# Rotated block order, one set of normalised taps in SBUF, and GpSimd taking half a product in the opening of a three-stage kernel

## The edit

The blocks are worked in the order 2, 3, ..., 15, 0, 1: the taps are laid into SBUF in that order, and loads and stores of x and out use `steps_of(b)`. The first block's window now lies wholly in its own partition and comes in two transfers: six rows, then the four at the far end. The eight shifted transfers and the two zeroings at the start are gone; the blocks that need a halo of another partition come last, and GpSimd zeroes the two rows before them. Later windows come in three transfers in place of one. VectorE writes one set of normalised taps, `taps0`, in SBUF, and both engines multiply by it; GpSimd no longer normalises for itself. Half of the heads of the product of tap 1 goes to GpSimd, as its third product, once TensorE has turned the product of tap 4, whose buffer it is written to.

```diff
+    ROTATE = 2
+    FIRST_ROWS = 4
+    def steps_of(b):
+        return (b + ROTATE) % BLOCKS * STEPS
-        pool_taps = hidden[:, 1, 0:TAPS].rearrange("p (c k) -> p c k", k=K)
+        taps0 = hidden[:, 1, 0:TAPS].rearrange("p (c k) -> p c k", k=K)
+        near_heads, far_heads = slice(0, HEADS // 2), slice(HEADS // 2, HEADS)
...
 SyncE
-                sp.dma_start(window[:, HALO * D:WIN * D], x_by_p[:, 0:STEPS * D]).then_inc(s_window0, 16)
-                for e in range(B):
-                    sp.dma_start(*halo_part(e, halo_rows[0], HALO // 2)).then_inc(s_halo_near, 16)
-                for e in range(B):
-                    sp.dma_start(*halo_part(e, halo_rows[0], 0)).then_inc(s_halo_far, 16)
+                sp.dma_start(window[:, FIRST_ROWS * D:WIN * D], x_by_p[:, (at - HALO + FIRST_ROWS) * D:(at + STEPS) * D]
+                             ).then_inc(s_window0, 16)
+                sp.dma_start(window[:, 0:FIRST_ROWS * D], x_by_p[:, (at - HALO) * D:(at - HALO + FIRST_ROWS) * D]
+                             ).then_inc(s_halo0, 16)
...
 GpSimd
+            def product0(j, dst, heads=slice(0, HEADS)):
+                return nc.gpsimd.tensor_tensor(
+                    dst[:, :].rearrange("p (c g) -> p c g", g=G)[:, heads, :],
+                    window[:, j * D:(j + STEPS) * D].rearrange("p (c g) -> p c g", g=G)[:, heads, :],
+                    taps0[:, heads, j:j + 1].to_broadcast([P, heads.stop - heads.start, G]), ALU.mult)
-            pool.wait_ge(s_norm0, 2)
-            nc.gpsimd.tensor_tensor(pool_taps, exps0,
-                                    denom[:, :].unsqueeze(2).to_broadcast([P, HEADS, K]), ALU.mult).then_inc(s_pool_taps, 1)
-            pool.wait_ge(s_pool_taps, 1)
+            pool.wait_ge(s_norm0, 3)
             pool.wait_ge(s_window0, 16)
-            pool.wait_ge(s_halo_near, 2 * B * 16)
-            pool.wait_ge(s_halo_zero, 2)
             product0(5, prod_even).then_inc(s_pool_set, 1)
-            pool.wait_ge(s_halo_far, 2 * B * 16)
+            pool.wait_ge(s_halo0, 16)
             product0(2, in_turned).then_inc(s_pool_set, 1)
+            pool.wait_ge(s_turned0, 2)
+            product0(1, prod_odd, far_heads).then_inc(s_pool_set, 1)
...
 VectorE
-                zt = taps_in_banks(up_pair[1])
-                nc.vector.tensor_tensor(zt, exps0.rearrange("p (a h) k -> p a h k", a=2),
-                                        denom[:, :].rearrange("p (a h) -> p a h", a=2).unsqueeze(3).to_broadcast(
-                                            [P, 2, HEADS // 2, K]), ALU.mult).then_inc(s_norm0, 1)
+                nc.vector.tensor_tensor(taps0, exps0, denom[:, :].unsqueeze(2).to_broadcast([P, HEADS, K]), ALU.mult
+                                        ).then_inc(s_norm0, 1)
                 dve.wait_ge(s_norm0, 3)
-                def product0(j, dst):
-                    return nc.vector.tensor_tensor(dst, by_step_pair(window[:, j * D:(j + STEPS) * D]),
-                                                   zt[:, :, :, j:j + 1].to_broadcast([P, 2, HEADS // 2, G]), ALU.mult)
+                def product0(j, dst, heads=slice(0, HEADS)):
+                    return nc.vector.tensor_tensor(
+                        by_head(dst[:, :])[:, heads, :], by_head(window[:, j * D:(j + STEPS) * D])[:, heads, :],
+                        taps0[:, heads, j:j + 1].to_broadcast([P, heads.stop - heads.start, G]), ALU.mult)
                 dve.wait_ge(s_window0, 16)
                 product0(6, six).then_inc(s_set0, 1)
-                dve.wait_ge(s_halo_near, 2 * B * 16)
-                dve.wait_ge(s_halo_zero, 2)
                 product0(4, four).then_inc(s_set0, 1)
+                dve.wait_ge(s_halo0, 16)
                 product0(3, three).then_inc(s_set0, 1)
-                dve.wait_ge(s_halo_far, 2 * B * 16)
                 dve.wait_ge(s_turned0, 1)
                 product0(0, six).then_inc(s_set0, 1)
                 dve.wait_ge(s_turned0, 2)
-                for a in range(2):
-                    nc.vector.tensor_tensor(four[:, a], by_step_pair(window[:, D:(1 + STEPS) * D])[:, a],
-                                            zt[:, a, :, 1:2].to_broadcast([P, HEADS // 2, G]), ALU.mult).then_inc(s_set0, 1)
+                product0(1, four, near_heads).then_inc(s_set0, 1)
...
 TensorE, turn_products0
-                pe.wait_ge(s_set0, 6)
+                pe.wait_ge(s_pool_set, 3)
                 add_turned(prod_odd, main, main_banks(0), False, True, far_steps).then_inc(s_in_main, 1)
```

More of the change, by code:

```diff
@@ L72, in swiglu_hardswish_kernel @@
     taps_by_p = taps_in.rearrange("b s h k -> (b s) (h k)").rearrange("(p t) c -> p (t c)", p=P)
+    ROTATE = 2
+    FIRST_ROWS = 4
+    LANDINGS = 3
+    def steps_of(b):
+        return (b + ROTATE) % BLOCKS * STEPS
     PARTS = 4
@@ L224, in swiglu_hardswish_kernel @@
         s_window0 = sem("s_window0")
-        s_halo_near = sem("s_halo_near")
-        s_halo_far = sem("s_halo_far")
+        s_halo0 = sem("s_halo0")
         s_taps_rest = sem("s_taps_rest")
@@ L268, in swiglu_hardswish_kernel @@
         s_lo0_tail = sem("s_lo0_tail")
-        s_pool_taps = sem("s_pool_taps")
         s_pool_set = sem("s_pool_set")
@@ L290, in as_f32 @@
             return ap.bitcast(F32)
[L292 to L298, removed]
         def by_parity(ap):
@@ L398, in store_last @@
         def store_last(eng, part):
-            first, last = (BLOCKS - 1) * STEPS + part.start, (BLOCKS - 1) * STEPS + part.stop
+            first, last = steps_of(BLOCKS - 1) + part.start, steps_of(BLOCKS - 1) + part.stop
             eng.dma_start(out_by_p[:, first * D:last * D], out_rows[:, part.start * D:part.stop * D]
@@ L429, in load_window0 @@
             def load_window0():
-                sp.dma_start(taps[:, 0:TAPS], taps_by_p[:, 0:TAPS]).then_inc(s_taps0, 16)
-                sp.dma_start(window[:, HALO * D:WIN * D], x_by_p[:, 0:STEPS * D]).then_inc(s_window0, 16)
-                for e in range(B):
-                    sp.dma_start(*halo_part(e, halo_rows[0], HALO // 2)).then_inc(s_halo_near, 16)
-                for e in range(B):
-                    sp.dma_start(*halo_part(e, halo_rows[0], 0)).then_inc(s_halo_far, 16)
+                at = steps_of(0)
+                sp.dma_start(taps[:, 0:TAPS], taps_by_p[:, ROTATE * TAPS:(ROTATE + 1) * TAPS]).then_inc(s_taps0, 16)
+                sp.dma_start(window[:, FIRST_ROWS * D:WIN * D], x_by_p[:, (at - HALO + FIRST_ROWS) * D:(at + STEPS) * D]
+                             ).then_inc(s_window0, 16)
+                sp.dma_start(window[:, 0:FIRST_ROWS * D], x_by_p[:, (at - HALO) * D:(at - HALO + FIRST_ROWS) * D]
+                             ).then_inc(s_halo0, 16)
             def load_window1():
-                sp.dma_start(window[:, WIN * D:(WIN + STEPS) * D], x_by_p[:, STEPS * D:2 * STEPS * D]
+                at = steps_of(1)
+                sp.dma_start(window[:, WIN * D:(WIN + STEPS) * D], x_by_p[:, at * D:(at + STEPS) * D]
                              ).then_inc(s_window, 16)
             def load_window(b):
-                sp.dma_start(window[:, 0:WIN * D], x_by_p[:, bass.ds((b * STEPS - HALO) * D, WIN * D)]
+                at = steps_of(b)
+                crosses = at < HALO
+                halo = HALO - at if crosses else HALO
+                sp.dma_start(window[:, halo * D:WIN * D], x_by_p[:, (at - HALO + halo) * D:(at + STEPS) * D]
                              ).then_inc(s_window, 16)
+                for e in range(B):
+                    p0, p1 = e * BATCH_P, (e + 1) * BATCH_P
+                    if crosses:
+                        sp.dma_start(window[p0 + 1:p1, 0:halo * D], x_by_p[p0:p1 - 1, (TPP - halo) * D:TPP * D]
+                                     ).then_inc(s_window, 16)
+                    else:
+                        sp.dma_start(window[p0:p1, 0:halo * D], x_by_p[p0:p1, (at - HALO) * D:at * D]
+                                     ).then_inc(s_window, 16)
             def bring_input(b):
@@ L459, in store @@
             def store(b):
-                rows = out_by_p[:, bass.ds(b * (STEPS * D), STEPS * D)].rearrange("(j q) (t d) -> j q t d", q=SQ, t=STEPS)
+                rows = out_by_p[:, steps_of(b) * D:(steps_of(b) + STEPS) * D].rearrange("(j q) (t d) -> j q t d", q=SQ, t=STEPS)
                 for j in range(P // SQ):
@@ L474, in _ @@
                 load_piece(q)
-            sp.dma_start(taps[:, TAPS:2 * TAPS], taps_by_p[:, TAPS:2 * TAPS]).then_inc(s_taps_next, 16)
+            sp.dma_start(taps[:, TAPS:2 * TAPS], taps_by_p[:, (ROTATE + 1) * TAPS:(ROTATE + 2) * TAPS]
+                         ).then_inc(s_taps_next, 16)
             for q in range(2, OWN - 1):
@@ L480, in _ @@
                 load_piece(q)
-            sp.dma_start(taps[:, 2 * TAPS:], taps_by_p[:, 2 * TAPS:]).then_inc(s_taps_rest, 16)
+            sp.dma_start(taps[:, 2 * TAPS:(BLOCKS - ROTATE) * TAPS], taps_by_p[:, (ROTATE + 2) * TAPS:]
+                         ).then_inc(s_taps_rest, 16)
```

(50 more changed lines are left out.)

## The program it belongs to

```python
# x: (2, 4096, 192), weight_gen: (2, 4096, 8 heads, 7 taps), all float32
w = exp(weight_gen - max over taps);  w = w / (sum over taps + 1e-9)
x_pad = six rows of zeros ahead of each of the 2 sequences
out[b, s, h, g] = sum over k of w[b, s, h, k] * x_pad[b, s + k, h, g]      # 8 heads of 24 columns
x = out.reshape(8192, 192)
x = (silu(x @ w_gate) * (x @ w_val)) @ w_out                               # 192 -> 1536 -> 192
h = x @ w_in                                                               # 192 -> 2048
out = (h * relu6(h + 3) / 6) @ w_out2                                      # 2048 -> 192
```

## Baseline

| | |
|---|---|
| time, median of 3 runs | 1182.06 us (1181.87 to 1182.12) |
| span of the profiled execution | 1180.5 us |
| TensorE matmul busy | 1175.2 us (100%) |
| TensorE weight load busy | 1064.9 us (90%) |
| VectorE busy | 875.6 us (74%) |
| ScalarE busy | 635.8 us (54%) |
| GpSimd busy | 44.2 us (4%) |
| granted TensorE clock | 9 tenths or more in all 40 slices |
| chain that ended last | TensorE 98% of the span |

### One profiled run, no edit

How to read it: one execution, slowest core, us unless ns; L and a number is a source line. 1 busy time by engine, 2 the same in 40 slices (tenths; PEclk the granted TensorE clock), 3 DMA queues, 4 the chain that set the end, 5 groups by cost and what they waited for, 6 DMA issues and landing times.

```text
span 1180.5 us, 26106 instructions
## 1 busy us (share of the span) xinstructions
PE 1175.2 (100%) x10389; PEld 1064.9 (90%) x10389; DVE 875.6 (74%) x1338; ACT 635.8 (54%) x1107; POOL 44.2 (4%) x41
## 2 busy tenths in 40 slices
PE   9999999999999999999999999999999999999998
PEld 7898888899998999889988888988889999899888
DVE  8898777868778686786867769677696776865565
ACT  6657466464563645536455463654636546364565
POOL 7340000000000000000000000000000000000000
PEclk9999999999999999999999999999999999999999
DMA  7311020110202002020020300203002020110000
GB/s 214 117 46 62 3 78 1 33 47 5 75 1 61 19 8 73 2 72 8 9 71 1 79 1 12 68 1 79 1 14 66 1 79 1 19 28 3 13 8 21
DMA packets 78008, 44.28 MB, mean 38 GB/s; under 512 B 54364, under 2 KB 70236, under 8 KB 77784
## 3 DMA queue, kind: packets, MB, share of 16 engines
q1 hardware_dynamic: 77648, 42.48, 13.5%
q10 hardware_dynamic: 264, 0.34, 0.1%
HBM read 30.99 MB, written 11.80 MB: 36 GB/s over the span
## 4 chain that ended last, share of the span: by engine, by line
PE 98%; DMA 0%; ACT 0%; POOL 0%; DVE 0%; SPq 0%; issue 0%; POOLq 0%
PE up_pair L1119 36%; PE acc L1134 25%; PE up_pair L1125 18%; PE acc L1141 17%; DMA window<-in_x_dram 0%; PE acc L1430 0%; PE acc L1437 0%; PE acc L1438 0%; PE acc L1431 0%; PE acc L1432 0%; PE acc L1119 0%; PE acc L1125 0%; POOL prod_even L525 0%; POOL in_turned L525 0%; ACT L720 0%; PE acc L1517 0%
## 5 line engine op out<-in xcount | busy, mean ns | idle before, releaser
L1119 PE MATMUL up_pair<-in_hi,up_hi 64*128 64x512 f32 x1264 | 351.9, 388 | 0.2 <-DVE hidden L918 0.2
L1119 PE MATMUL up_pair<-in_lo,up_hi 64*128 64x512 f32 x1268 | 351.6, 386 | 0.0
L1119 PE MATMUL up_pair<-in_hi,up_lo 64*128 64x512 f32 x1268 | 351.5, 386 | 0.0
L1134 PE MATMUL acc<-hid_lo,dn_hi 64*128 64x512 f32 x862 | 332.9, 386 | 0.0
L1134 PE MATMUL acc<-hid_hi,dn_hi 64*128 64x512 f32 x862 | 332.9, 386 | 0.0
L1141 PE MATMUL acc<-hid_lo,dn_tail 64*128 64x512 f32 x862 | 332.9, 386 | 0.0
L1141 PE MATMUL acc<-hid_hi,dn_tail 64*128 64x512 f32 x862 | 332.8, 386 | 0.0
L1134 PE MATMUL acc<-hid_hi,dn_lo 64*128 64x512 f32 x862 | 332.8, 386 | 0.0
L926 DVE TENSOR_TENSOR hid_lo<-hidden,hid_hi 128x512 fp32r<-128x512 f32 x439 | 305.9, 697 | 2.3 <-ACT hid_hi L604 1.4
L921 DVE SCALAR_TENSOR_TENSOR hidden<-hidden,up_pair 128x512 f32<-128x512 f32 x250 | 171.8, 688 | 183.0 <-ACT hidden L597 182.7
L597 ACT ACTIVATE hidden<-up_pair,half_col 128x512 f32<-128x512 f32 x250 | 172.3, 690 | 208.2 <-DVE hid_lo L926 145.9
(11 more groups left out here) (177 smaller groups left out, 1437.2 us busy)
## 6 DMA issues: line engine op xcount, KB each, us to landing
window<-in_x_dram SPq DMA_DIRECT2D x14, 960.0 KB, 5.4
out_dram<-out_rows SPq DMA_DIRECT2D x360, 16.0 KB, 1.5
turned_dram<-in_turned SPq DMA_DIRECT2D x56, 96.0 KB, 4.6
out_main<-turned_dram SPq DMA_DIRECT2D x14, 256.0 KB, 2.8
in_tail<-turned_dram SPq DMA_DIRECT2D x28, 128.0 KB, 3.0
stage<-in_moe_w_out_dram SPq DMA_DIRECT2D x7, 384.0 KB, 4.2
taps<-in_weight_gen_dram SPq DMA_DIRECT2D x1, 1568.0 KB, 8.2
stage<-in_moe_w_in_dram SPq DMA_DIRECT2D x4, 256.0 KB, 3.6
```

The source lines that it names most:

```text
L1119: return nc.tensor.matmul(dst[:, :], w[lane[half], col:col + P], a[lane[half], :], start=first and product == 0, stop=False)
L1134: return nc.tensor.matmul(acc[y][0], w[lane[half], k, :], a[lane[half], n % RING, :], start=half == LOW and product == 0 and k == 0, stop= ...
```

## Forecast, written ahead of the run

The prediction took the opening to be bound by the first block's seven products; turns between VectorE and GpSimd cost 3.2 us, or 4.5 with a weight difference, taken as 4 us: 1186.0 us, 8 times in 10 between 1183.6 and 1188.2.

## On the chip

Run time stayed within half a per cent, up by 0.43%.

The kernel became slower: 1187.03 us median of 5 runs (1186.35 to 1188.13) beside 1182.12 us (1181.87 to 1182.24) of the kernel before in the same rounds, 4.9 us more. The ratio is 1.0043, with a 95% interval of 1.0032 to 1.0053. The profiled execution has a span of 1185.2 us, 4.7 us more than before.

A forecast was written before the change was run, and what follows sets the result against it.

The forecast's parts named there:

- only the opening counts: From about 17 us TensorE never waits, so what the opening loses or gains goes into the time in full.
- the engines take turns by the instruction: First block's products: VectorE instructions with two SBUF operands alternate with GpSimd's, 1.74 us in place of 0.68 in earlier rows.
- the way to the other side: First block's products: taps broadcast over 24 columns are read too seldom to block; 0.4 us gain, 1181.7 us; within 0.2%: 0.18.
- The size of the turns: First block's products: 4.5 x 0.87 + 2.5 x 1.5 = 7.7 us from 5.5, last done at 13.2 in place of 10.0.
- that case: GpSimd's first weight difference, about 1.3 us, comes in ahead of VectorE's last half product: 4.5 us later.
- the two sums: Delay of the opening's last product: 3.2 us from products alone, 4.5 us with one weight difference among them.
- The gain that the change would have had without turns: Opening: GpSimd starts at about 5.6 us in place of 6.59, VectorE is done at 9.5, TensorE ends 0.4 us earlier.

The follow-up runs named there:

- the rotation alone: The change with separate taps as before (PSUM for VectorE) and all of tap 1's product on VectorE, leaving the new block order and its transfers: 1182.12 us beside 1182.27.

## Looking back

### Why the prediction was right

The forecast was 1186.0 us, slower, and the time was 1187.03 us: right in direction and reason, 1.0 us short in size.

**The main cause.** VectorE's products of the first block read window and taps both from SBUF, where the kernel before read the taps from PSUM, and in this form they didn't run beside GpSimd's products: the two engines took turns, a whole instruction each. A product took 2.30 us on VectorE and 2.25 on GpSimd in place of 0.95 and 1.55, the last one ended at 13.9 us in place of 10.0, and TensorE, which hardly waits later on, ended 4.9 us later. The kernel before with this part alone took 1188.05 us; the change with this part alone undone took 1182.35 us, both beside 1182.27.

**That only the opening counts** held. From TensorE's last wait in the opening to the end the two kernels take 1163.6 and 1163.7 us, and the new order of blocks with its transfers, alone, measured 1182.12 beside 1182.27 us. Three transfers for a window in place of one cost nothing that shows.

**That the engines take turns by the instruction** had been read from later differences in the kernel before: 1.74 us in place of 0.68, ending 0.55 us behind GpSimd's instruction. It held for the products, too. Beside GpSimd each one ended 0.81 us behind GpSimd's, and GpSimd's 1.40 us behind VectorE's. I had named as the way to the other side that a tap broadcast over 24 columns is read too seldom to block. It isn't: beside GpSimd such a product took 2.3 us, also when each engine had a taps tile of its own (1187.54 us in all), and 0.95 us with GpSimd silent.

The Trainium skill (SBUF — State Buffer, Who interferes with whom) says that a VectorE instruction with two SBUF inputs contends with a GpSimd one that reads SBUF, and that one with at most one SBUF input doesn't, outside of the modes in which VectorE uses both of its ports. This case's traces agree for the products: 2.30 us with two, 0.95 us with one, both beside GpSimd.

**The size of the turns.** I had summed 7.7 us of turns for the products, or 9.0 with one weight difference of GpSimd among them, and so put the last product 3.2 or 4.5 us later. One weight difference did come in, ahead of VectorE's last half product. The sum was 8.5 us (0.96 + 2.22 + 2.22 + 1.54 + 1.55) and the delay 3.9, in between, mainly since a pair of products takes 2.22 us where I had counted 0.87 + 1.5. My sum for that case was thus 0.6 us too long (4.5 against 3.9). The 4 us that I forecast was a choice between the two sums, and its good fit is in part luck: what the turns were over-counted by, the clock, which the sum didn't have, added again.

**The term that I left out** is the clock of TensorE. I took the delay of the products as that of the end. But TensorE, which before turned product after product without long waits, now stood still for 1.5 and 1.1 us, and its granted clock fell to 0.50 from 10.9 to 17 us. The start of the rounding thus moved by 4.4 us, not by 3.9. With small matmuls in these waits the clock stayed at 1.00, the rounding began 4.1 us later than before, and the time was 1186.44 us. The two runs of the change itself with the highest mean clock took the same (1186.35 and 1186.36 us), the three with a lower one 1187.03 to 1188.13. So about 0.6 us of the median's 4.9 were the clock's, and what is left, 4.3 us, is near the 4 that I gave for the turns.

**The gain that the change would have had without turns**, 0.4 us by my sum, is mostly not there. With VectorE's taps in PSUM and all the rest of the change, the first rounding began 0.24 us earlier, and the time was the same (1182.35 beside 1182.27 us), because GpSimd's third product put off the weight differences that TensorE needs next (the second was ready at 12.5 us); I had looked at the end of the products and not at what GpSimd has to do next. Without the third product too, with the rotation alone, TensorE's last start of the opening came 0.29 us earlier and the time was 1182.12 us, which isn't clear of noise: no run here shows the 0.4 us.

### What to carry to other kernels

Before work is shared between VectorE and GpSimd, look where VectorE's operands lie: with one of two in PSUM both ran at full speed (0.95 and 1.54 us), with both in SBUF they took turns (2.30 and 2.25 us), and VectorE alone was then 2.7 us faster over seven products than the two together. A second copy that looks needless may be what keeps two engines apart, if it lies in PSUM; a second copy in SBUF changed nothing (1187.54 us). Ahead of moving work off a chain, look at the engine that runs just behind it: it may be the next chain, as GpSimd's weight pieces were here. When, with the rotation alone, ScalarE's rounding of one weight piece was moved behind the first Silu to shorten the chain, GpSimd got that piece 2.4 us later and the kernel took 1183.05 us, where 1181.9 or less was expected.

### What the runs showed that was not expected

VectorE's addition of a constant to 128x32 numbers, a TENSOR_SCALAR with one SBUF input, also waits for GpSimd. In the kernel in which VectorE made all seven products it took 1.15 us, begun 0.18 us behind a GpSimd instruction of 1.29 us, ended 0.04 us behind that one's end, and stood in the chain. In the kernel with the rotation alone and ScalarE's rounding moved behind the first Silu, GpSimd was idle by then:

```profile
14.13 0.18 DVE L783 TENSOR_SCALAR denom<-denom 128x32 f32<-128x32 f32 x1
```

It took 0.18 us there. So the smallest instruction of a chain can take nearly as long as a whole GpSimd instruction, though it doesn't cost the end as much: by my estimate 0.3 us in that kernel, where ScalarE's result was ready at 17.78 us and VectorE took it up at 18.11. The Trainium skill (SBUF — State Buffer, Who interferes with whom) names `tensor_scalar` among the operations that can enter a mode in which VectorE uses both of its ports and contends with GpSimd; 0.18 against 1.15 us agrees with it.

What sets who goes first when both wait wasn't tried. As long as both had such an instruction ready, the two engines alternated in every kernel here. Only with no GpSimd instruction ready did VectorE run twice in a row. In the kernel with GpSimd's half given back, its two half products of tap 1 ended at 14.40 and 14.87 us, behind GpSimd's last instruction at 13.98; the kernel before with the shared SBUF set alone shows the same.
